# Attention weights held against V: x comes out turned, and the weights are divided before they are turned

**Profiler page.** How to read it: one execution, slowest core, us unless ns; L and a number is a source line. 1 busy time by engine, 2 the same in 40 slices (tenths; PEclk the granted TensorE clock), 3 DMA queues, 4 the chain that set the end, 5 groups by cost and what they waited for, 6 DMA issues and landing times.

```text
span 1179.1 us, 25351 instructions
## 1 busy us (share of the span) xinstructions
PE 1091.8 (93%) x9818; PEld 927.4 (79%) x9819; DVE 797.4 (68%) x1645; ACT 542.9 (46%) x929; POOL 445.5 (38%) x561
## 2 busy tenths in 40 slices
PE   5989999999999899899999999897899999999996
PEld 4878898888888788788988898795677777777774
DVE  5998999999999999999999996004322221221211
ACT  3656666657776666776677566210011111111110
POOL 1235455535554445545465355311411111111111
PEclk9899999989999899999989899897799999999999
DMA  6820000211010200000000000560141714411110
GB/s 140 257 64 22 2 8 2 48 35 36 22 28 3 60 21 21 15 9 2 9 15 1 14 3 8 205 244 14 45 152 57 278 67 163 159 69 36 35 36 4
DMA packets 81692, 70.99 MB, mean 60 GB/s; under 512 B 61935, under 2 KB 61935, under 8 KB 81586
## 3 DMA queue, kind: packets, MB, share of 16 engines
q1 hardware_dynamic: 77586, 58.26, 16.0%
q0 software_dynamic: 4000, 11.28, 2.9%
HBM read 60.08 MB, written 11.27 MB: 61 GB/s over the span
## 4 chain that ended last, share of the span: by engine, by line
PE 57%; DVE 26%; issue 5%; ACT 4%; SPq 4%; POOL 3%; DMA 1%; ACTq 0%; POOLq 0%; DVEq 0%
PE SIX L1255 14%; DVE TOP L867 13%; DVE BIG L876 12%; PE PM L1262 10%; PE PM L1131 10%; PE PM L1128 6%; PE SIX L1083 4%; PE SIX L1069 3%; PE SIX L1054 2%; PE SIX L1262 2%; PE PM L1163 2%; SPq L449 1%; POOL P L532 1%; SPq L448 1%; ACT BIG L688 1%
## 5 line engine op out<-in xcount | busy, mean ns | idle before, releaser
L867 DVE MAX8 TOP<-BIG 128x8 f32<-128x576 f32 x576 | 404.2, 742 | 13.3 <-ACT BIG L682 13.3
L876 DVE MATCH_REPLACE8 BIG<-TOP,BIG 128x576 f32<-128x576 f32 x432 | 316.4, 737 | 0.0
L532 POOL TENSOR_TENSOR P<-BIG,P 128x576 f32<-128x576 f32 x144 | 202.9, 1431 | 172.5 <-ACT P L671 172.2
L1131 PE MATMUL PM<-XM,WMIX 128*128 128x128 f32 (+3 forms) x1728 | 227.7, 289 | 6.5 <-ACT LG L760 5.6
L1131 PEld LDWEIGHTS PM<-XM,WMIX 128*128 128x128 f32 x1728 | 215.5, 198 | 10.0 <-ACT LG L760 6.0
L1003 DVE TENSOR_SCALAR WMIX<-SIX 128x512 f32<-128x512 f32 x22 | 15.2, 692 | 237.9 <-PE SIX L1255 237.9
L1128 PE MATMUL PM<-KSQ,WMIX 128*128 128x128 f32 (+3 forms) x1152 | 145.2, 282 | 0.0
L1128 PEld LDWEIGHTS PM<-KSQ,WMIX 128*128 128x128 f32 x1152 | 138.3, 192 | 1.4
L1262 PE MATMUL PM<-BIG,WMIX 128*128 x288 | 126.6, 592 | 0.0
L671 ACT ACTIVATE P<-BIG,NB 128x576 f32<-128x576 f32 x144 | 103.3, 766 | 50.3 <-DVE NB L853 50.3
L1083 PE MATMUL SIX<-BIG 128*64 128x65 f32 x2880 | 104.8, 230 | 2.9 <-ACT BIG L688 2.8
(11 more groups left out here) (129 smaller groups left out, 1133.4 us busy)
## 6 DMA issues: line engine op xcount, KB each, us to landing
BIG<-in_moe_w SPq DMA_DIRECT2D x16, 2048.0 KB, 12.9
x_rows<-XROW SPq DMA_DIRECT2D x24, 192.0 KB, 2.0
BIG<-in_k SPq DMA_DIRECT2D x32, 128.0 KB, 2.5
BIG<-in_q SPq DMA_DIRECT2D x32, 128.0 KB, 2.5
BIG<-in_v SPq DMA_DIRECT2D x32, 128.0 KB, 2.4
WMIX<-in_moe_w_k SPq DMA_DIRECT2D x1, 2048.0 KB, 8.9
WMIX<-in_moe_w_v SPq DMA_DIRECT2D x1, 2048.0 KB, 14.5
WMIX<-in_moe_w_r SPq DMA_DIRECT2D x1, 1024.0 KB, 10.8
```

What stands on the lines that cost most here:

```text
L532: nc.gpsimd.tensor_tensor(P[n % 2][:, t, :], SC[n % 3][:, t, :], P[n % 2][:, t, :], ALU.subtract).then_inc(sub_done, 1)
L867: nc.vector.max(TOP[:, n % 2, t, 8 * r:8 * r + 8], src[:, t, :]).then_inc(top, 1)
L876: nc.vector.match_replace(WK[:, t, :], TOP[:, n % 2, t, 8 * r:8 * r + 8], src[:, t, :], NEG).then_inc(top, 1)
L1131: last = nc.tensor.matmul(o, (wk if kind == "k" else wr)[:, c, f * 128:(f + 1) * 128], XM[:, at % 2, "kr".index(kind), c, 0:n], start=(c = ...
```

**Timings so far.**

| | before |
|---|---|
| median of 3 runs | 1181.82 us (1177.48 to 1182.88) |
| the profiled execution, its own time | 1180.96 us |
| its span in the profile | 1179.1 us |
| mean granted TensorE clock | 0.957 of full speed |
| TensorE matmul busy | 1091.8 us, 93% |
| VectorE busy | 797.4 us, 68% |
| ScalarE busy | 542.9 us, 46% |
| GpSimd busy | 445.5 us, 38% |
| chain that ended last, by engine | PE 57%, DVE 26%, issue 5%, ACT 4% |

**Reference program.**

```python
def _attn_ref(q, k, v):                      # 4 batches, 8 heads, 576 tokens, head_dim 64
    scores = scale * np.matmul(q, k.transpose(0, 1, 3, 2))
    kth = np.partition(scores, -32, axis=-1)[..., -32:-31]
    scores = np.where(scores >= kth, scores, -1000000000.0)
    attn = np.exp(scores - np.max(scores, axis=-1, keepdims=True))
    attn = attn / (np.sum(attn, axis=-1, keepdims=True) + 1e-09)
    return np.matmul(attn, v)
# x: the heads side by side, (4, 576, 512)
def _moe_ref(x, mu_k, mu_r, w_k, w_v, w_r):
    x_prev = x moved by one token
    xk = mu_k * x + (1.0 - mu_k) * x_prev
    xr = mu_r * x + (1.0 - mu_r) * x_prev
    k = np.maximum(xk @ w_k, 0.0)
    return sigmoid(xr @ w_r) * (k * k @ w_v)
# then _moe2_ref: each token goes to one of 8 experts (512 -> 1024 -> 512), all in float32
```

**Modification.** V is held in TensorE and the turned weights stream through it, so that a step's product is 128 features (two heads) by 128 tokens and is copied by ScalarE straight into XT, which is now double-buffered by batch. The job "X" is gone. The weights are divided by their sums before they are turned: ScalarE sums them as it exponentiates (accum_out), VectorE takes the reciprocals once a step, ScalarE divides slot 0 and GpSimd slot 1. The turning stands in slot n + 3 (LAG) in place of n + 2, and P has three buffers. ROOM goes from 2.6 to 2.75 in both places. Mixing of a block's feature chunk c waits for the last step that writes it. Not shown below are the semaphores and where small buffers lie.

```diff
-def overwritten(q):
-    c = q % CPB
-    return [i for i, (b, t0, n, _) in enumerate(BLOCKS) if b == q // CPB - 1 and t0 < min((c + 1) * 128, S) + 1 and t0 + n >= c * 128]
+def steps_of(i, c):
+    b, t0, n, _ = BLOCKS[i]
+    return max(k for k, (b_, h, p) in enumerate(STEPS) if b_ == b and (p == c if h < FULL else p == c // 2)
+               and 128 * h < t0 + n and t0 <= min(128 * (h + 1), S))
...
         return [cost] * (len(slices_of(job)) * (2 if kind == "v" else 1))
-    return [{"K": 0.45, "Q": 0.45, "T": 0.25, "X": 0.45, "l": 1.4, "g": 0.45}[kind]]
-ROOM = {"A": 2.6, "B": 2.6}
+    return [{"K": 0.45, "Q": 0.45, "T": 0.25, "l": 1.4, "g": 0.45}[kind]]
+LAG = 3
+ROOM = {"A": 2.75, "B": 2.75}
...
         todo += [(kind, g, 0, max(g - 2 if g < PAIRS else g, (g // PAIRS - 1) * SPB)) for kind in "KQT"]
-    for q in range(B * CPB):
-        todo.append(("X", q, 0, chunk_end(q) + 3))
...
         todo += rows + logits if i < NBLK - 1 else logits + rows
-    rank = {"K": 0, "Q": 0, "T": 0, "X": 1, "l": 2, "g": 2, "v": 2, "r": 2, "k": 2}
+    rank = {"K": 0, "Q": 0, "T": 0, "l": 2, "g": 2, "v": 2, "r": 2, "k": 2}
...
             return False
-        if k < ready or kind == "X" and k == ready and place != "B":
+        if k < ready:
             return False
-        if kind == "X":
-            return all(mixed.get((i, c), k) < k for i in overwritten(at) for c in range(DC))
...
             for c in range(DC):
-                if free and (i, c) not in mixed and drained.get(("X", q, 0), k + 1) <= k and all(
+                if free and (i, c) not in mixed and steps_of(i, c) + LAG <= k and all(
...
-CHUNKS = sorted(range(B * CPB), key=chunk_end)
-SEEN = {chunk_end(q): i for i, q in enumerate(CHUNKS)}
...
-def seen_at(n):
-    b, c, _ = STEPS[n]
-    return CHUNKS.index(b * CPB + c)
-def columns(n):
-    return H if STEPS[n][1] < FULL else H // 2
...
         KQT = [carve(PAIRS * 2 * S).rearrange("p (n w s) -> p n w s", n=PAIRS, w=2) for _ in range(2)]
-        V = [carve(H * CPB * (D + 1)).rearrange("p (h c d) -> p h c d", h=H, c=CPB) for _ in range(2)]
+        V = [carve(H * CPB * D).rearrange("p (h c d) -> p h c d", h=H, c=CPB) for _ in range(2)]
...
-        PF = [sb(f"P{i}", [128, 2 * S]) for i in range(2)]
+        PF = [sb(f"P{i}", [128, 2 * S]) for i in range(2)] + [carve(2 * S)]
         P = [t.rearrange("p (t s) -> p t s", t=2) for t in PF]
-        TOP = sb("TOP", [128, 2, 2, TOPK])
+        TOP = carve(2 * 2 * TOPK).rearrange("p (n t x) -> p n t x", n=2, t=2)
         NB = sb("NB", [128, 2, 2, 2])
-        OS = sb("OS", [128, 2, H, D + 1])
-        DEN = sb("DEN", [128, 2, H])
-        RD = sb("RD", [128, 2, H])
-        XR = sb("XR", [128, 2, H, D])
-        XT = sb("XT", [128, DC, S + 1])
+        SUMS = sb("SUMS", [128, 2, 2])
+        DEN = sb("DEN", [128, 2, 2])
+        RD = sb("RD", [128, 2, 2])
+        XT = sb("XT", [128, 2, DC, S + 1])
...
             for i, t in enumerate(V):
-                for n, (part, value) in enumerate(((t[:, :, 0:FULL, D:D + 1], 1.0), (t[0:64, 0::2, FULL, D:D + 1], 1.0),
-                                                   (t[64:128, 1::2, FULL, D:D + 1], 1.0), (t[64:128, 0::2, FULL, :], 0.0),
-                                                   (t[0:64, 1::2, FULL, :], 0.0))):
-                    nc.gpsimd.memset(part, value).then_inc(v_set, 1)
-                    wait(pool, v_set, 5 * i + n + 1)
-            nc.gpsimd.memset(XT[:, :, 0:1], 0.0)
+                nc.gpsimd.memset(t[64:128, 0::2, FULL, :], 0.0).then_inc(v_set, 1)
+                nc.gpsimd.memset(t[0:64, 1::2, FULL, :], 0.0).then_inc(v_set, 1)
+                wait(pool, v_set, 2 * i + 2)
+            nc.gpsimd.memset(XT[:, :, :, 0:1], 0.0)
...
                     wait(pool, relu_done, 2 * n + t + 1)
-                    nc.gpsimd.tensor_tensor(P[n % 2][:, t, :], SC[n % 3][:, t, :], P[n % 2][:, t, :], ALU.subtract).then_inc(sub_done, 1)
-            def normalize(n):
-                i = SEEN[n]
-                cols = columns(n)
-                wait(pool, rc_done, i + 1)
-                if i >= 2:
-                    wait(pool, job_done, PLACE_OF["X", CHUNKS[i - 2], 0] + 1)
-                nc.gpsimd.tensor_tensor(XR[:, i % 2, 0:cols, :], OS[:, i % 2, 0:cols, 0:D],
-                                        RD[:, i % 2, 0:cols].unsqueeze(2).to_broadcast([128, cols, D]), ALU.mult).then_inc(norm_done, 1)
+                    nc.gpsimd.tensor_tensor(P[n % 3][:, t, :], SC[n % 3][:, t, :], P[n % 3][:, t, :], ALU.subtract).then_inc(sub_done, 1)
+            def divide(n):
+                wait(pool, rc_done, n + 1)
+                nc.gpsimd.tensor_scalar(P[n % 3][:, 1, :], P[n % 3][:, 1, :], RD[:, n % 2, 1:2], None, ALU.mult).then_inc(scaled[1], 1)
...
                 u = MIX_PLACE[i, c]
-                _, t0, n, q = BLOCKS[i]
-                wait(pool, job_out, PLACE_OF["X", q, 0] + 1)
-                nc.gpsimd.tensor_tensor(DX[:, u % 2, 0:n], XT[:, c, 1 + t0:1 + t0 + n], XT[:, c, t0:t0 + n], ALU.subtract).then_inc(dx_done, 1)
+                b, t0, n, _ = BLOCKS[i]
+                wait(pool, o_ready, steps_of(i, c) + 1)
+                nc.gpsimd.tensor_tensor(DX[:, u % 2, 0:n], XT[:, b % 2, c, 1 + t0:1 + t0 + n], XT[:, b % 2, c, t0:t0 + n], ALU.subtract).then_inc(dx_done, 1)
...
                 u = MIX_PLACE[i, c]
-                _, t0, n, _ = BLOCKS[i]
+                b, t0, n, _ = BLOCKS[i]
...
                         wait(pool, job_done, last_job("kr"[w], i - 2) + 1)
-                    nc.gpsimd.tensor_tensor(XM[:, i % 2, w, c, 0:n], MT[:, u % 2, w, 0:n], XT[:, c, t0:t0 + n], ALU.add).then_inc(mix_done, 1)
+                    nc.gpsimd.tensor_tensor(XM[:, i % 2, w, c, 0:n], MT[:, u % 2, w, 0:n], XT[:, b % 2, c, t0:t0 + n], ALU.add).then_inc(mix_done, 1)
...
                 products(k, "A1")
-                if k - 3 in SEEN:
-                    normalize(k - 3)
+                if 0 <= k - 2 < NSTEPS:
+                    divide(k - 2)
...
                     wait(act, topk_done, n + 1)
-                    wait(act, tr_done, n - 1)
-                    nc.scalar.activation(P[n % 2][:, t, :], SC[n % 3][:, t, :], ACT.Relu, bias=NB[:, n % 2, t, 1:2], scale=-HUGE).then_inc(relu_done, 1)
+                    wait(act, tr_done, n - 2)
+                    nc.scalar.activation(P[n % 3][:, t, :], SC[n % 3][:, t, :], ACT.Relu, bias=NB[:, n % 2, t, 1:2], scale=-HUGE).then_inc(relu_done, 1)
...
                 wait(act, sub_done, 2 * n + t + 1)
-                nc.scalar.activation(P[n % 2][:, t, :], P[n % 2][:, t, :], ACT.Exp, bias=NB[:, n % 2, t, 0:1]).then_inc(exp_done, 1)
+                nc.scalar.activation(P[n % 3][:, t, :], P[n % 3][:, t, :], ACT.Exp, bias=NB[:, n % 2, t, 0:1],
+                                     accum_out=SUMS[:, n % 2, t:t + 1]).then_inc(exp_done, 1)
...
                 b, c, p = STEPS[n]
-                i = seen_at(n)
                 wait(act, pv_done, n + 1)
-                wait(act, norm_done, i - 1)
-                nc.scalar.activation(OS[:, i % 2, 2 * p:2 * p + 2, :], PO, ACT.Copy).then_inc(o_ready, 1)
+                if b >= 2:
+                    wait(act, mix_done, 2 * max(MIX_PLACE[i, d] for i in range(NBLK) if BLOCKS[i][0] == b - 2 for d in range(DC)) + 2)
+                if c < FULL:
+                    nc.scalar.activation(XT[:, b % 2, p, 1 + 128 * c:1 + 128 * (c + 1)], PO, ACT.Copy).then_inc(o_ready, 1)
+                else:
+                    nc.scalar.activation(XT[:, b % 2, 2 * p:2 * p + 2, 1 + 128 * c:1 + S], PO.rearrange("p (h x) -> p h x", h=2),
+                                         ACT.Copy).then_inc(o_ready, 1)
...
-                i = SEEN[n]
-                cols = columns(n)
-                wait(act, o_ready, n + 1)
-                wait(act, rc_done, i - 1)
-                nc.scalar.activation(DEN[:, i % 2, 0:cols], OS[:, i % 2, 0:cols, D], ACT.Copy, bias=1e-9).then_inc(den_done, 1)
+                wait(act, exp_done, 2 * n + 2)
+                wait(act, rc_done, n - 1)
+                nc.scalar.activation(DEN[:, n % 2, :], SUMS[:, n % 2, :], ACT.Copy, bias=1e-9).then_inc(den_done, 1)
+            def divide(n):
+                wait(act, rc_done, n + 1)
+                nc.scalar.activation(P[n % 3][:, 0, :], P[n % 3][:, 0, :], ACT.Copy, scale=RD[:, n % 2, 0:1]).then_inc(scaled[0], 1)
...
                                          ACT.Copy).then_inc(job_out, 1)
-                elif kind == "X":
-                    c = at % CPB
-                    for i in overwritten(at):
-                        wait(act, mix_done, 2 * MIX_PLACE[i, DC - 1] + 2)
-                    if c < FULL:
-                        nc.scalar.activation(XT[:, :, 1 + c * 128:1 + (c + 1) * 128], bank[:, :].rearrange("p (d x) -> p d x", d=DC),
-                                             ACT.Copy).then_inc(job_out, 1)
-                    else:
```

(81 more changed lines are left out.)

**Effect.** New time over old: 0.9844, so faster.

The changed kernel takes 1161.16 us (median of 4 runs, 1158.67 to 1164.1) against 1180.16 us beside it. The ratio is 0.9844, with a 95% interval from 0.9827 to 0.9861: a fall of 1.6%, or 19 us, clear of the noise though under 2%, where 7 us were forecast. The profiled execution took 1164.1 us, its span is 1162.2 us.

The account below looks back on a forecast made before the run. The prediction took VectorE to bound the kernel until the last top-32 search. Earlier last products (-8 us, reciprocals paid), a closed gap (-1.5) and contention and buffer waits (+2.5) gave -7 us: 1175 us, between 1161 and 1192.

Parts of the forecast that it names:

- Until the last search the kernel was said to be bound by VectorE: Between 200 and 400 us VectorE is busy 200.00 of 200 us; a step takes about 9.8 us.
- 52 more reciprocals of 0.17 us: In the search stage, VectorE does 72 reciprocals instead of 20, so the stage grows by 9 us.
- ScalarE was to get near 1.3 us a step and GpSimd about 0.6: Division on both engines, sums and a small copy on ScalarE, all fitting into their idle time.
- The way to the slow side: ScalarE delivers scores or denominators late in steps that also mix: +21 us, so 1196; chance of slower 0.24.
- TensorE's time for the product with V: Half as many matmuls of twice the columns, so time taken as unchanged.
- The gain was to be the last block's products starting 8 us before 759.87: Behind the last search, the last mix is ready near 752, 8 us before 759.87, the 9 us of reciprocals paid.
- 1.5 us were to be regained in the gap ahead of those products: Behind the last search, 1.5 us regained if the last block's first products come without the gap ahead of them.
- The sum, -7: Whole kernel: -8 - 1.5 + 2.5 = -7 us, the 2.5 for contention and buffers that are waited for.
- the stated range: Whole kernel: 1175 us expected, between 1161 and 1192; chances 0.46 faster, 0.30 the same, 0.24 slower.

**Why the time fell by 19 us and not by 7.**

**Main cause.** The change lets TensorE's jobs stand in a better order, and by that TensorE owes less when the search ends. x needs no turning, so each feature chunk of a block may be mixed from the third slot on behind the step that writes it, where before all four were mixed in one slot once the whole chunk of tokens had been turned. ROOM, which says how many jobs a slot takes, was raised from 2.6 to 2.75 with it. In units of the kernel's own cost table the jobs left behind the last step fell from 56.7 to 39.0, and the stage from the end of the search to the last v product from 75.5 to 55.5 us, while the search ended only 4.0 us later. The number that shows it: the changed arithmetic in the old order of jobs, with jobs of the old turnings' size in their places, took 1178.5 us against 1179.6 for the kernel before (ratio 1.0006, interval 0.9979 to 1.0033), and in the new order 1161.2. The two parts of the new order are both needed. With ROOM 2.75 but all four feature chunks mixed in one slot again, the last of them a slot later, the kernel took 1180.6 us, with ROOM alone put back 1172.1, and ROOM alone in the kernel before gave nothing (1178.3). The removed turnings as mere work are worth about 2 us, which is within the noise: with them put back and nothing waiting for them it took 1163.0.

Step by step:

- *Until the last search the kernel was said to be bound by VectorE.* For the search itself that held: between 200 and 725 us VectorE waited 0.9 us in the kernel before, and a step took 9.7 us. It does not say when the kernel ends. With the changed arithmetic in the old order VectorE did not wait at all in that stretch, the search ended at 722.75 us, earlier than the new order's 729.35, and the kernel was 17 us slower, as the stage behind the search took 78.6 us in place of 55.5. Nor does the chain that ended last decide it: from 679 to 720 us it runs through TensorE alone in the kernel before, and in the new arithmetic with the old order it runs through VectorE to 713 us, and the two kernels take the same time.
- *52 more reciprocals of 0.17 us were to lengthen the search by 9 us.* Right in kind, too large. A reciprocal of two columns was busy 0.14 us and pushed the median step by 0.06 us (9.72 to 9.78). Without the reciprocals the search ended 7.0 us earlier (722.4 against 729.35), of which 5.3 us are left when the start and VectorE's other waits are taken out. The search grew by 4.0 us only: VectorE's first search instruction also starts 0.7 us earlier (11.84 against 12.55), and the rest lies in single long steps, which differ from order to order.
- *ScalarE was to get near 1.3 us a step and GpSimd about 0.6, and both to have the idle time for it.* ScalarE got 0.9 us a step (63 us in all) and GpSimd 1.5 (106 us), more than twice its forecast, as its division of one slot alone took 1.72 us. They fit all the same. Without the reciprocals, but with both divisions and the sums, VectorE's median step was back at 9.72 us. The way to the slow side (ScalarE delivering scores and denominators late) did not come about at this order, with 5.0 and 0.9 us of such waits between 200 and 720 us. It is real in the others: 15.3 us with ROOM put back, 15.1 with the mixing held.
- *TensorE's time for the product with V was taken as unchanged.* It held nearly: 104.8 us for 2880 records before, 100.1 for 1600 after. A record costs 36 ns with 65 columns before and 63 ns with 128 or 64 after, where a record of 128 columns over the full array costs some 120 (24 in 2.94 us). By these lengths two run at a time in both: their outputs lie in different halves of the partitions. This agrees with the Trainium skill, "TensorE: Matmul & The Clock Gate", Part 3, by which matmuls whose outputs fall into different column groups of the array run concurrently.
- *The gain was to be the last block's products starting 8 us before 759.87, as x is ready sooner.* This is the step that failed. The 64 records at 759.87 belonged to the last block but one. The last block's products began at 781.42 before and at 765.20 after, 16.2 us earlier. x was ready sooner much as forecast: the last block's mixing was done at 760.1 before and at 753.9 after (forecast near 752). But TensorE began the block's products only 21.3 us behind that before and 11.3 us after. What set their start was not when x was there but what TensorE still owed: jobs of 56.7 units behind the last step before, 39.0 after. x's way was shorter in the old order of jobs too, and the chain there began its last pieces at 781.73 all the same.
- *1.5 us were to be regained in the gap ahead of those products.* The gap was larger than that. TensorE stood idle 4.67 us ahead of the 64 records, for a small copy of ScalarE that stood in its queue behind the last block's mixing, and that mixing stood in GpSimd's queue behind a square of a k product (754.36). The granted clock was then 0.50, or 1.2 GHz, from 759.86 to 763.50, and the 64 records took 9.25 us where they take 7.31. It is the place of the mixing in the queues that costs here: with x coming straight, in the old order, the same wait was again 4.67 us.
- *The sum, -7.* The stage behind the search was -20.0 us and the search +4.0; of the routing and the experts -0.9. That makes the two profiled spans differ by 16.9 us; the medians differ by 19.0. No term of the sum was the work that TensorE owes behind the search. That 1161.2 us still lies at the edge of the stated range, from 1161 on, is luck, as that work was no part of it.

The last block in the timelines, the kernel before and then the kernel after:

```profile
755.36 0.76 POOL L549 TENSOR_TENSOR DX<-XT 128x129 f32<-128x129 f32 x2
...
758.55 1.59 POOL L559 TENSOR_TENSOR XM<-MT,XT 128x129 f32<-128x129 f32 x4
...
759.86 9.25 PE L1131 MATMUL PM<-XM,WMIX 128*128 128x128 f32 x64 [4.67 <-ACT LG L760]
...
781.27 12.38 PE L1131 MATMUL PM<-XM,WMIX 128*128 128x129 f32 x96
```

```profile
753.03 0.87 POOL L540 TENSOR_TENSOR XM<-MT,XT 128x129 f32<-128x129 f32 x2 [0.52 <-ACT MT L705]
...
765.05 12.61 PE L1105 MATMUL PM<-XM,WMIX 128*128 128x129 f32 x96
```

The longest waits within the search show one way in which an order loses time: TensorE waits for a bank that ScalarE has still to empty, its clock falls from 2.4 to 1.2 GHz, scores come late, and VectorE, which has no slack, stands still. The changed kernel itself has one such case left. Its timeline from 513 us, TensorE and VectorE:

```profile
513.56 5.49 PE L1102 MATMUL PM<-KSQ,WMIX 128*128 128x128 f32 x24 [2.86 <-ACT BIG L713]
...
521.68 0.76 DVE L848 MAX8 BIG<-BIG 128x8 f32<-128x576 f32 x1 [4.95 <-ACT BIG L664]
```

24 records took 5.49 us where they take 2.94 at full clock, after 2.86 us of waiting, and VectorE lost 4.95 us. The Trainium skill, "TensorE: Matmul & The Clock Gate", Part 1, says that a hardware block sets this clock by how busy TensorE has recently been; the trace agrees, as the clock in 513.5 to 519 us was 0.50 and before it TensorE had been busy 1.71 of 4.5 us.

Open: why the orders lose what they lose in the search. Four feature chunks mixed in one slot do not do it alone, as VectorE waited 0.9 us (200 to 725 us) in the kernel before and not at all with the changed arithmetic in the old order, both with ROOM 2.6. With ROOM 2.75 such mixing came with 12.3 us of waits in the old arithmetic and 15.1 in the new. But the spread mixing had 15.3 us of waits at ROOM 2.6 and 5.9 at 2.75, so neither part is good or bad by itself. The waits show where the time is lost, not that any such order must lose it, and single long steps come and go with the order. No rule found here says ahead of a run that just this order is the best of those tried. Other values of ROOM for the changed kernel, and the mixing a slot earlier in the old kernel, which its data do not allow, were not tried.

**What to carry to other kernels.**

An engine at 100% is not proof that it sets the end: look at what the others still owe when it is done, and identify each piece of the tail by its count and its shape (96 + 64 records of 129 columns were the last block, 64 records of 128 columns were not). When a change both alters arithmetic and frees the order of work, run the new arithmetic in the old order: it separates the two in one run. When a run puts one part of an order back, check where everything else then stands: an edit meant to hold the mixing for one slot also put four pieces of it into the same slot. And where two engines are both nearly full, a packing parameter tuned for the old order is worth retuning with it, as its gain can be given back in stalls of the other engine: ROOM 2.75 was worth 11 us in the new order and nothing in the old.

**What the runs showed of the hardware that was not expected.**

- GpSimd's multiplication of 128x576 float32 by a value per partition took 1.72 us, by an immediate constant 1.65 us, while a subtraction of two tensors of that size took 1.42 us and a multiply-and-add with two constants 0.62 us for 128x512. The one-input form was the slower one. The Trainium skill, "GPSIMD Engine Reference", section 4.1, has one-input work at roughly line rate and two-input work about twice slower than VectorE; here the measurement decides for the single multiplication, and the multiply-and-add agrees with the page.
- ScalarE's sum beside an activation is an instruction of its own, 0.19 to 0.20 us, that reads the accumulator; the exponent itself stayed at 0.77 us.
- In two places a wait of TensorE (2.9 and 5.9 us) was followed by a stretch at a granted clock of 0.50, that is 1.2 GHz, and VectorE, two engines away, then stood still for 5.0 and 3.9 us.
